# Linear attention and two expert layers: the key transposes of the next pair are issued after the rows of the pair before

**Profiler page.** The page is one execution under the profiler, slowest core; times in us unless marked ns, Lnnn a source line. Parts: engine busy times, 40 slices in busy tenths (PEclk is TensorE's granted clock), DMA queues, the critical chain, the costliest instruction groups (busy, mean ns, idle before and its releaser), DMA issues.

```text
span 722.0 us, 12780 instructions
## 1 busy us (share of the span) xinstructions
PE 694.1 (96%) x4780; PEld 622.6 (86%) x4780; DVE 404.1 (56%) x589; ACT 279.2 (39%) x593; POOL 140.6 (19%) x143
## 2 busy tenths in 40 slices
PE   7899999995999999999999999999999999999995
PEld 6798888884999999999999988988988988889875
DVE  6999999986766665545455544233233243242331
ACT  3466555564666664535445432022022021120120
POOL 6756565613412200000000000110200200101002
PEclk8999999997999999999999999999999999999998
DMA  8998777612867554243333300000000100000001
GB/s 170 210 193 166 166 166 165 187 34 64 274 178 206 167 166 132 89 132 110 108 120 112 95 0 1 23 22 1 34 11 1 44 0 12 34 0 23 23 0 44
DMA packets 148680, 66.44 MB, mean 92 GB/s; under 512 B 119560, under 2 KB 146320, under 8 KB 148624
## 3 DMA queue, kind: packets, MB, share of 16 engines
q1 hardware_dynamic: 132592, 51.43, 28.1%
q0 software_dynamic: 3072, 9.54, 4.2%
q10 hardware_dynamic: 12960, 4.73, 2.4%
HBM read 56.14 MB, written 9.54 MB: 91 GB/s over the span
## 4 chain that ended last, share of the span: by engine, by line
PE 90%; DVE 3%; issue 2%; ACT 1%; DMA 1%; POOL 1%; ACTq 0%; DVEq 0%; POOLq 0%
PE bank L1480 13%; PE bank L1481 13%; PE bank L1482 13%; PE score_banks L1480 7%; PE score_banks L1481 7%; PE score_banks L1482 7%; PE score_banks L1527 4%; PE turn_banks L1481 3%; PE turn_banks L1480 3%; PE turn_banks L1482 3%; PE turn_banks L1514 3%; PE bank L1569 3%; PE bank L1599 2%; PE bank L1585 2%; PE bank L1547 1%
## 5 line engine op out<-in xcount | busy, mean ns | idle before, releaser
L701 POOL DMA_INDIRECT out_dram<-o_put,slot_tok x24 | 25.2, 1050 | 438.5 <-DVE o_put L1450 438.5
L1480 PE MATMUL bank<-hh,w2h 128*128 128x432 f32 x192 | 69.3, 361 | 0.0
L1481 PE MATMUL bank<-hl,w2h 128*128 128x432 f32 x192 | 69.0, 359 | 0.0
L1482 PE MATMUL bank<-hh,w2l 128*128 128x432 f32 x192 | 68.9, 359 | 0.0
L1401 DVE SCALAR_TENSOR_TENSOR hl<-score_banks,hh 128x432 fp32r<-128x432 f32 x48 | 29.2, 608 | 66.6 <-ACT hh L915 65.0
L966 ACT CAST gh<-g 128x512 fp32r<-128x512 f32 x36 | 22.3, 619 | 105.7 <-PE bank L1482 59.7
L1480 PE MATMUL score_banks<-xh,w1h 128*128 128x432 f32 x144 | 52.9, 367 | 0.3 <-DVE xl L1363 0.3
L915 ACT ACTIVATE hh<-score_banks 128x432 fp32r<-128x432 f32 x48 | 25.5, 532 | 70.4 <-PE score_banks L1482 70.4
L1482 PE MATMUL score_banks<-xh,w1l 128*128 128x432 f32 x144 | 51.7, 359 | 0.0
L1481 PE MATMUL score_banks<-xl,w1h 128*128 128x432 f32 x144 | 51.6, 358 | 0.0
L1459 DVE TENSOR_TENSOR g<-bank,g 128x512 f32<-128x512 f32 x18 | 12.5, 692 | 66.0 <-ACT g L962 66.0
(11 more groups left out here) (239 smaller groups left out, 1733.7 us busy)
## 6 DMA issues: line engine op xcount, KB each, us to landing
w_raw<-in_moe_w_dram SPq DMA_DIRECT2D x77, 384.0 KB
raw_w<-in_w_dram SPq DMA_DIRECT2D x32, 144.0 KB, 3.1
raw_k<-in_k_dram SPq DMA_DIRECT2D x32, 144.0 KB, 3.3
raw_r<-in_r_dram SPq DMA_DIRECT2D x32, 144.0 KB, 3.4
vals<-in_v_dram SPq DMA_DIRECT2D x32, 144.0 KB, 2.9
x_tokens<-x_rows ACTq DMA_DIRECT2D x32, 144.0 KB, 3.0
w_raw<-in_moe_w_out_dram SPq DMA_DIRECT2D x3, 384.0 KB
w_more<-in_moe_w_dram SPq DMA_DIRECT2D x2, 384.0 KB
```

The lines of the kernel that those rows point to most:

```text
L701: pool.indirect_dma_start(out=out, out_offset=bass.IndirectOffsetOnAxis(ap=slot_tok[:, n:n + 1], axis=0), in_=o_put[:, n % SB, :], in_offs ...
L1480: pe.matmul(dst, sh, mh_, start=first, stop=False)
L1481: pe.matmul(dst, sh, ml_, start=False, stop=False)
L1482: return pe.matmul(dst, sl_, mh_, start=False, stop=last)
```

**Timings so far.**

| what | value |
|---|---|
| device time, median of three | 723.81 us |
| the profiled execution | 723.76 us, span 722.0 us |
| TensorE matmul (PE) busy | 694.1 us, 96% |
| VectorE (DVE) busy | 404.1 us, 56% |
| ScalarE (ACT) busy | 279.2 us, 39% |
| GpSimd (POOL) busy | 140.6 us, 19% |
| chain that ended last | PE 90%, DVE 3% |
| first and last key multiply (L1043, 16 of them) | start at 9.4 and 146.5 us |
| one mask (L1071), at 109.35 us | 1.00 us |

**Reference program.**

```python
# attention, for every batch b and head h; state is 48 x 48
for t in range(S):
    cur = np.einsum('bhd,bhe->bhde', u[None] * kt, vt)
    y[:, :, t] = np.einsum('bhd,bhde->bhe', rt, state + cur)
    state = wt[:, :, :, None] * state + np.einsum('bhd,bhe->bhde', kt, vt)
...
x = np.ascontiguousarray(attn_out.transpose(0, 2, 1, 3)).reshape(B * S, H * D)   # 3072 x 384
# experts: the one expert of the largest cosine logit, for each token
out[mask] = gate_w[mask, None] * (np.maximum(x[mask] @ w1[e], 0.0) @ w2[e])
# MLP
h = np.maximum(np.maximum(x @ w1, x @ w2), x @ w3)
return (h @ w_out).astype(np.float32)
```

**Change tried.** Only TensorE's own order of work inside a round changes. Before, the key transposes of the next round came first, then the back-turn of this round's keys, then the first half of the token rows of the round before. Now the token rows come first, then the back-turn, then the key transposes. No instruction is added or removed, and no wait is changed. In round 0 the order stays as it was, and the last round has no key transposes.

```diff
             for n in range(ALL):
-                if n == 0:
-                    keys(0)
+                if n:
+                    rows_of(n - 1, 0)
+                keys(n)
                 if n + 1 < ALL:
                     turn_raw(n + 1, "k")
-                if n:
-                    keys(n)
-                    rows_of(n - 1, 0)
                 scores(n, 1)
```

**After the run.** The edit cost 0.84% of the run time.

The changed kernel takes 729.88 us (median of four runs, 729.72 to 729.94), against 723.79 us for the kernel before: 6.09 us more, a ratio of 1.0084 (95% interval 1.0066 to 1.0101).

What follows compares the result with a forecast made beforehand. TensorE and DVE were taken as both full in the attention rounds, their shared loop growing from 9.01 to 6.38 + 3.1 = 9.5 us; 12 x 0.5 is 6 us, plus about 0.6, on 723.8; stated 730.2 us, range 727.6 to 732.2.

Steps and rivals of the forecast that it cites:

- A loss in proportion to the move: Follow-up rival, attention rounds: each move of the key transposes costs its share of 1.29 us, of 6.6 us lost.
- DVE's list alone: Attention rounds: after the key multiply, own terms, mask, forward products and carry on DVE set the 6.38 us to next scores.

**Why the prediction was right.**

**The main cause.** The change made the kernel 6.09 us slower because the transposes of the next round's keys end too late for VectorE (DVE). They were moved behind 1.29 us of other TensorE work, the turn of this round's keys back into rows (the back-turn) and the token rows of the round before. DVE multiplies its products of the decay into the transposed keys (the key multiply), between two masks that it lays on the scores. It used to start the key multiply 2.38 to 2.50 us after TensorE had started the round's first scores, when the mask before it ended; now it starts 3.07 or 3.08 us after them, and 0.47 to 0.57 us of that is idle time on DVE in plain rounds, those without extra small work on DVE. The multiply starts the work that the next round's scores need, 6.4 us later, so the hole lengthens the round: from 9.01 to 9.51 us on average over the twelve rounds that follow round 2. With the transposes alone put back in front, the rest of the change kept, the kernel took 723.18 us. That shows the cause.

**Where the rounds are bound.** The prediction said that TensorE and DVE are both full in the attention rounds, though DVE is busy only 56% of the whole span. That holds: in the kernel before, from 26 to 149.5 us of the trace, DVE was busy for 121.8 and TensorE for 120.3 of 123.5 us. After the change DVE was busy for 123.1 of the 130 us from 26 to 156.

**The slack and the threshold.** The prediction read from the trace that the transposes were hidden behind the mask, and that only what reaches past it would count. Two runs show this. With 0.54 us of work ahead of the transposes (the keys' back-turn) the kernel took 723.76 us, nothing lost. With 0.75 us ahead (the token rows) the multiply of plain rounds started 2.53 us after the first scores, 0.03 to 0.15 us past the old start, and the kernel took 724.11 us. With both ahead, 1.29 us, it took 729.88 us. A loss in proportion to the move would have given 726.5 and 727.1 us for the first two. Work ahead of the transposes costs nothing up to the end of the mask, and what reaches past it is lost in full in each plain round: with both ahead these took 9.45 to 9.47 us instead of 8.76 to 8.88. In the four rounds with extra work on DVE the multiply had been later anyway, and they lost less.

**The sum.** Expected were a multiply about 3.1 us after the first scores, a round of 9.5 us, twelve rounds of 0.5 us and 0.6 us more for the first one: 6.6 us. Measured are 3.07 us, 9.51 us, and a multiply in round 14 that is 6.63 us late. That the mean agrees to 0.01 us is in part luck. Ten of the twelve rounds took 9.45 to 9.47 us, and the mean is made up by two that the forecast did not have: one of 9.65 us, which had taken 9.64 before, and one of 9.82 us, in which DVE idled for 0.43 us that nothing in the trace explains. Left out was the last round. It has no key transposes, and the token rows there fill 0.52 us in which TensorE waited for ScalarE's copy; so 6.11 us are lost at its end, and 6.09 in the time. The sum as it stands gives 723.8 + 6.6 = 730.4 us, though 730.2 was stated. Both are a little high for this reason, and near the measured 729.88 us.

**The path through the round was only one of three.** The prediction explained the 6.38 us from the key multiply to the next first scores by DVE's list alone, up to the state and the scaled r. That is true in the trace, but two further ways are as long or nearly so in the changed kernel. The multiply at 114.92 us is followed by the second mask, which ends at 117.48; only then can TensorE transpose r into the banks that the mask has read (117.62), and after the key values and the score part it comes to the state matmuls at 120.44, just when the state (ends 120.35) is there. The third way is the transposes of w, the decay inputs of a later round. They use the bank that the multiply reads and start at 116.03, 0.15 us after it ends.

Three runs take these ways apart, each with the late key transposes kept. With the w transposes moved behind the token rows, the kernel took 729.86 us: TensorE's wait of 0.33 us only moved to the r transposes, as 0.42 us, and the other two ways still held. With DVE's sum of own terms put ahead of the multiply, which shortens the first two ways by 0.68 us (the second mask starts 0.86 us after the multiply instead of 1.54), it took 727.95 us: plain rounds fell to 9.17 to 9.24 us and no further, held by the w way, with TensorE idle for 0.39 us until the multiply had freed the bank. With both edits it took 723.69 us, the time of the kernel before. So late transposes need not cost anything. They cost because the order of DVE's list put nothing else in the hole, and because all ways from the multiply were of nearly one length. What the two edits would bring with the transposes in front was not measured. There is little room for it: with both edits TensorE was busy for 121.7 of the 123.5 us from 26 to 149.5, in the kernel before for 120.3.

**ScalarE.** The prediction said that the earlier token rows and key rows of ScalarE would bring nothing. In the rounds that have key transposes this holds: with the transposes put back in front and the rows kept early, the key multiplies stood at 38.37 and 146.51 us, just as before. In the last round it did not hold as said: TensorE had waited 0.52 us for ScalarE's copy there, and that wait is gone. Two things remove it, and no run takes them apart: the token rows in front need only the first half of the copy, and the copy itself starts earlier, at 152.91 us instead of 153.36 with the transposes put back in front, after first scores at the same time (152.89 and 152.88 us). ScalarE's earlier start may thus have helped.

**What to carry to other kernels.**

When an item moves in one engine's order, read how long before its use it was ready. The slack is free, and what goes beyond it is paid in full in every pass of a loop that has none left. Ask next what the engine left waiting could do in the hole, and look for further ways of the same length before expecting a single edit to win the time back: here either of two edits alone gave 0 and 1.9 us, and both gave 6.2. A share of 56% for the whole kernel says nothing of a stage in which the engine is full.

**What the runs showed of the hardware that I had not expected.**

In the profiled execution of the changed kernel with only DVE's sum of own terms moved ahead of the key multiply, the granted clock was 0.57 between 31 and 35 us, where it was 1.00 in the kernel before. It is the share of 2.4 GHz, so most of this stretch ran at the lower level of 1.2 GHz. In the 7 us ahead of it TensorE had been busy for 5.30 us, against 6.25 in the kernel before and 6.29 in the changed kernel, and neither of these fell. Its longest idle stretch there was 1.10 us, up to 31.10 us, while it waited for the key multiply. That execution took 729.47 us and the three others of the same kernel 727.88 to 727.99. Whether they had the same low stretch no trace shows; it could explain the 1.5 us. These are the windows from 24 to 31 and from 31 to 35 us of that execution (busy us and instructions of each engine, granted clock, DMA share, GB/s):

```profile
24.00:31.00 7.00, 5.30 (x73) 4.40 (x69) 6.67 (x7) 2.51 (x7) 6.84 (x6) 1.00 0.94 192
31.00:35.00 4.00, 3.90 (x26) 3.60 (x26) 2.95 (x3) 2.02 (x5) 2.30 (x2) 0.57 1.10 216
```

One round of the changed kernel took 9.82 us, although nothing in it is late by a semaphore. The mask ended at 133.78 us and the key transposes at 133.76, but the multiply started at 134.21, after 0.43 us that the profile calls "issue". The changed kernel with only the w transposes moved has the same gap at the same place (0.43 us, up to 134.19 us). Both kernels have one of the same length in front of a backward scan of the decay, up to 80.69 us before the change and 83.96 us after it. What DVE did in these gaps stays open.
